# A new order of calls on all five engines of a fused attention and two-MLP kernel

### Which function is being tuned?

```python
for t in range(S):                                  # B=4, H=8, S=768, D=48
    cur = np.einsum('bhd,bhe->bhde', u[None] * kt, vt)
    y[:, :, t] = np.einsum('bhd,bhde->bhe', rt, state + cur)
    state = wt[:, :, :, None] * state + np.einsum('bhd,bhe->bhde', kt, vt)
...
h = x @ w_in                                        # 3072 x 384 x 1024
e = np.exp(h - np.max(h, axis=-1, keepdims=True))
solu = h * (e / (np.sum(e, axis=-1, keepdims=True) + 1e-09))
ln = (solu - mu) / np.sqrt(var + 1e-06) * g_ln
y1 = ln @ w_out                                     # 3072 x 1024 x 384
...
r = np.maximum(y1 @ w_in2, 0.0)                     # 3072 x 384 x 2048
out = (r * r) @ w_out2                              # 3072 x 2048 x 384
```

### Which lines change?

Only the five tables of places are changed, on all five engines and for all seven kinds of turn; the functions and the instructions that they issue stay as they are. For the tables 5 and 6 of the tensor engine the orders read like this (`S` a half level of scores, `b` a bonus, `H` a half of `hidden1`, `U` up, `D` down, `ln` a layernorm transpose, `K` `k_natural`, `R` `read_state`, `O` `output`, `St` `state_step`, `N` a third of `narrow1`):

The diff, cut to the tensor engine's first table and its last two:

```diff
 PE_AT = [
-    {"level": ((3, 0), (4, 6), (5, 9), (8, 11), (10, 13), (12, 14)), "bonus": (2, 7), "k_natural": 15, "output": 16, "state": 17, "read_state": 1},
+    {"level": ((0, 3), (1, 6), (7, 8), (9, 10), (11, 12), (13, 14)), "bonus": (4, 5), "k_natural": 15, "output": 16, "state": 17, "read_state": 2},
...
-    {"level": ((1, 2), (6, 11), (10, 14), (16, 15), (23, 22), (24, 25)), "bonus": (5, 7), "k_natural": 31, "output": 34, "state": 38, "read_state":
-     33, "hidden1": ((4, 9), (18, 19)), "ln": (27, 35), "narrow": (39, 41, 42), "up": (3, 8, 12, 21, 26, 29, 32, 37), "down": (0, 13, 17, 20, 28, 30,
-     36, 40)},
-    {"level": ((1, 0), (5, 3), (9, 10), (12, 11), (19, 21), (20, 22)), "bonus": (6, 4), "k_natural": 30, "output": 33, "state": 41, "read_state": 32,
-     "hidden1": ((7, 8), (17, 18)), "ln": (28, 36), "narrow": (38, 39, 40), "up": (2, 14, 16, 24, 26, 29, 34, 37), "down": (13, 15, 23, 25, 27, 31,
-     35, 42)},
+    {"level": ((6, 4), (7, 8), (13, 15), (14, 16), (24, 23), (26, 25)), "bonus": (5, 9), "k_natural": 31, "output": 35, "state": 38, "read_state":
+     33, "hidden1": ((0, 11), (19, 20)), "ln": (27, 34), "narrow": (39, 40, 41), "up": (1, 3, 10, 17, 22, 28, 32, 37), "down": (2, 12, 18, 21, 29,
+     30, 36, 42)},
+    {"level": ((0, 2), (4, 5), (9, 10), (11, 12), (20, 19), (21, 22)), "bonus": (3, 1), "k_natural": 30, "output": 35, "state": 37, "read_state":
+     33, "hidden1": ((6, 8), (17, 18)), "ln": (31, 34), "narrow": (39, 40, 41), "up": (7, 13, 15, 24, 26, 28, 32, 38), "down": (14, 16, 23, 25, 27,
+     29, 36, 42)},
 ]
```

More of the change, by code:

```diff
@@ L50 @@
 SP_AT = [
[L51 to L62, removed]
+    {"load_w": 7, "load_odd": 0, "load_k": 2, "repack": 6, "load_r": 3, "load_v": 8, "load": {5: 1, 6: 4, 7: 5, 8: 9}},
@@ new lines @@
+    {"load_w": 3, "load_odd": 2, "load_k": 7, "repack": 4, "load_r": 1, "load_v": 8, "keep": {8: 6}, "load": {9: 0, 10: 5}},
+    {"load_w": 6, "load_odd": 10, "load_k": 14, "repack": 13, "load_r": 12, "load_v": 16, "keep": {9: 2, 10: 4, 11: 7, 12: 8, 14: 11, 13: 17},
+     "load": {11: 0, 12: 1, 13: 3, 14: 5, 15: 9, 16: 15}},
+    {"load_w": 18, "load_odd": 9, "load_k": 17, "repack": 19, "load_r": 14, "load_v": 20, "keep": {15: 1, 16: 3, 17: 6, 18: 7, 21: 11, 19: 12, 20:
+     15, 22: 16}, "load": {17: 0, 18: 2, 19: 4, 20: 5, 21: 8, 22: 10, 23: 13}, "load_w2": {16: 21}},
@@ new lines @@
+    {"load_w": 3, "load_odd": 12, "load_k": 13, "repack": 10, "load_r": 0, "load_v": 15, "keep": {23: 4}, "load_w2": {17: 1, 18: 2, 19: 5, 20: 6,
+     21: 7, 22: 8, 23: 9, 25: 11, 24: 14, 26: 16}},
+    {"load_w": 6, "load_odd": 11, "load_k": 10, "repack": 8, "load_r": 9, "load_v": 12, "store": 2, "load_w2": {3: 0, 4: 1, 5: 3, 6: 4, 7: 5, 8:
+     7, 9: 13, 10: 14}},
+    {"load_w": 7, "load_odd": 0, "load_k": 3, "repack": 9, "load_r": 12, "load_v": 8, "load_w2": {11: 1, 12: 2, 13: 4, 14: 5, 15: 6, 16: 10, 17:
+     11, 18: 13}},
@@ L71 @@
-    {"level": ((3, 8), (5, 9), (12, 13), (14, 15), (21, 23), (22, 24)), "bonus": (4, 10), "k_natural": 31, "output": 34, "state": 37, "read_state":
-     33, "hidden1": ((1, 6), (17, 18)), "ln": (29, 36), "narrow": (39, 40, 41), "up": (2, 7, 11, 20, 25, 28, 30, 38), "down": (0, 16, 19, 26, 27, 32,
-     35, 42)},
-    {"level": ((4, 2), (9, 3), (13, 14), (16, 15), (23, 21), (24, 22)), "bonus": (8, 5), "k_natural": 31, "output": 34, "state": 38, "read_state": 33,
-     "hidden1": ((7, 11), (19, 20)), "ln": (30, 36), "narrow": (39, 40, 41), "up": (0, 6, 12, 18, 25, 28, 32, 37), "down": (1, 10, 17, 26, 27, 29, 35,
-     42)},
@@ new lines @@
+    {"level": ((4, 1), (6, 3), (11, 10), (13, 12), (14, 16), (15, 17)), "bonus": (5, 2), "k_natural": 19, "output": 22, "state": 26, "read_state":
+     21, "hidden1": ((0, 7), (8, 9)), "ln": (18, 20), "narrow": (23, 24, 25)},
+    {"level": ((7, 4), (9, 6), (15, 23), (16, 24), (21, 27), (22, 28)), "bonus": (8, 10), "k_natural": 32, "output": 35, "state": 38,
+     "read_state": 34, "hidden1": ((0, 2), (17, 19)), "ln": (33, 36), "narrow": (39, 40, 41), "up": (1, 3, 5, 13, 20, 25, 30, 37), "down": (14, 11,
+     12, 18, 26, 29, 31, 42)},
@@ new lines @@
+    {"level": ((4, 7), (9, 8), (13, 14), (16, 15), (21, 22), (23, 24)), "bonus": (5, 6), "k_natural": 31, "output": 34, "state": 37, "read_state":
+     33, "hidden1": ((1, 2), (18, 19)), "ln": (29, 35), "narrow": (39, 40, 41), "up": (3, 10, 12, 20, 26, 28, 30, 36), "down": (0, 11, 17, 25, 27,
+     32, 38, 42)},
+    {"level": ((4, 1), (6, 2), (11, 13), (12, 14), (20, 21), (22, 23)), "bonus": (3, 5), "k_natural": 30, "output": 35, "state": 38, "read_state":
+     34, "hidden1": ((8, 10), (19, 24)), "ln": (31, 36), "narrow": (39, 40, 41), "up": (0, 7, 15, 17, 25, 28, 32, 37), "down": (9, 16, 18, 26, 27,
+     29, 33, 42)},
@@ L83 @@
 ]
 DVE_AT = [
[L85 to L101, removed]
@@ L102 @@
-    {"bonus": (2, 0), "carry": ((3, 1), (6, 5), (9, 8), (19, 13), (24, 18), (34, 30)), "w_products": 4, "scores": ((7, 10), (11, 12), (20, 17), (23,
-     21), (28, 29)), "output": 40, "state": 45, "x_low": 46, "max": (14, 26), "gate": (16, 31), "variance": (25, 35), "normalise": (32, 36), "ln_low":
-     (39, 41), "square": (15, 22, 27, 33, 37, 38, 42, 43), "y_low": 44},
+    {"bonus": (0, 2), "carry": ((1, 6), (4, 8), (7, 12), (11, 16), (17, 21), (10, 26)), "w_products": 3, "scores": ((9, 13), (15, 19), (18, 20),
+     (22, 24), (23, 25)), "output": 30, "state": 32, "x_low": 34, "piece": {0: 14, 1: 27, 2: 28, 3: 29, 4: 31, 5: 33}, "masks": 5},
@@ new lines @@
+    {"bonus": (1, 0), "carry": ((4, 3), (7, 6), (10, 11), (15, 13), (18, 21), (32, 33)), "w_products": 5, "scores": ((9, 8), (19, 20), (22, 26),
+     (23, 28), (24, 29)), "output": 37, "state": 41, "x_low": 40, "max": (12, 16), "gate": (17, 27), "variance": (25, 31), "normalise": (30, 34),
+     "ln_low": (35, 36), "y_low": 42, "piece": {6: 2, 7: 14, 8: 38, 9: 39}},
+    {"bonus": (0, 1), "carry": ((2, 3), (6, 7), (10, 14), (19, 21), (24, 31), (41, 42)), "w_products": 5, "scores": ((13, 23), (15, 25), (20, 30),
+     (22, 32), (29, 37)), "output": 46, "state": 48, "x_low": 50, "max": (8, 27), "gate": (16, 35), "variance": (33, 39), "normalise": (40, 43),
+     "ln_low": (44, 47), "square": (9, 11, 17, 28, 34, 38, 49, 51), "y_low": 52, "piece": {10: 4, 11: 12, 12: 18, 13: 26, 14: 36, 15: 45}},
@@ new lines @@
+    {"bonus": (0, 1), "carry": ((2, 3), (8, 7), (13, 12), (20, 19), (27, 26), (44, 42)), "w_products": 5, "scores": ((10, 15), (16, 17), (22, 25),
+     (24, 28), (35, 34)), "output": 49, "state": 53, "x_low": 52, "max": (14, 32), "gate": (21, 38), "variance": (29, 39), "normalise": (36, 43),
+     "ln_low": (47, 50), "square": (9, 18, 30, 37, 41, 45, 48, 51), "piece": {16: 4, 17: 6, 18: 11, 19: 23, 20: 31, 21: 33, 22: 40, 23: 46}},
+    {"bonus": (0, 2), "carry": ((1, 3), (7, 5), (11, 10), (15, 12), (17, 21), (32, 37)), "w_products": 4, "scores": ((6, 13), (8, 14), (18, 20),
+     (23, 25), (26, 27)), "output": 40, "state": 43, "x_low": 45, "max": (16, 31), "gate": (22, 34), "variance": (28, 36), "normalise": (30, 38),
+     "ln_low": (39, 41), "square": (9, 19, 24, 29, 33, 35, 42, 44), "y_low": 46},
@@ new lines @@
+    {"bonus": (0, 1), "carry": ((2, 3), (6, 5), (9, 10), (15, 16), (25, 23), (31, 30)), "w_products": 4, "scores": ((12, 11), (14, 13), (21, 19),
+     (26, 24), (35, 34)), "output": 41, "state": 45, "x_low": 46, "max": (17, 28), "gate": (20, 32), "variance": (27, 37), "normalise": (29, 38),
+     "ln_low": (40, 42), "square": (8, 18, 22, 33, 36, 39, 43, 44), "take_block": 7},
+    {"bonus": (1, 0), "carry": ((2, 3), (5, 7), (9, 11), (15, 13), (27, 16), (29, 23)), "w_products": 4, "scores": ((10, 6), (12, 8), (20, 24),
+     (21, 25), (28, 35)), "output": 40, "state": 43, "x_low": 44, "max": (14, 30), "gate": (18, 32), "variance": (22, 36), "normalise": (26, 37),
+     "ln_low": (39, 41), "square": (17, 19, 31, 33, 34, 38, 42, 45), "y_low": 46},
@@ L105 @@
 ]
 ACT_AT = [
[L107 to L111, removed]
@@ L112 @@
-    {"side": ((0, 5), (14, 20), (23, 29)), "right": ((3, 4), (9, 7), (15, 12), (18, 21), (22, 27)), "place": (28, 33), "level5": (31, 34),
-     "k_natural": 36, "output": 39, "x_high": 42, "exp": (10, 24), "squares": (16, 32), "ln_high": (35, 40), "narrow": (41, 43, 45), "relu": (1, 8,
-     13, 17, 25, 30, 38, 44), "y_high": 46, "piece": {10: 2, 11: 6, 12: 11, 13: 19, 14: 26, 15: 37}},
-    {"side": ((1, 3), (13, 11), (17, 20)), "right": ((4, 2), (8, 9), (14, 12), (16, 19), (24, 25)), "place": (30, 29), "level5": (31, 36),
-     "k_natural": 39, "output": 41, "x_high": 43, "exp": (15, 28), "squares": (21, 34), "ln_high": (37, 42), "narrow": (45, 46, 47), "relu": (7, 10,
-     23, 27, 32, 35, 40, 44), "piece": {16: 0, 17: 5, 18: 6, 19: 18, 20: 22, 21: 26, 22: 33, 23: 38}},
@@ L118 @@
-    {"side": ((8, 2), (11, 7), (19, 20)), "right": ((0, 1), (3, 5), (6, 9), (13, 10), (21, 16)), "place": (26, 23), "level5": (27, 25), "k_natural":
```

(42 more changed lines are left out.)

### Where does the old version spend its time?

How to read it: one execution, slowest core, us unless ns; L and a number is a source line. 1 busy time by engine, 2 the same in 40 slices (tenths; PEclk the granted TensorE clock), 3 DMA queues, 4 the chain that set the end, 5 groups by cost and what they waited for, 6 DMA issues and landing times.

```text
span 793.5 us, 25802 instructions
## 1 busy us (share of the span) xinstructions
PE 749.8 (95%) x10624; PEld 634.6 (80%) x10624; DVE 494.6 (62%) x1075; ACT 445.3 (56%) x967; POOL 158.0 (20%) x242
## 2 busy tenths in 40 slices
PE   2669989999999999999999999999999999999997
PEld 2549778778897888888788888788888788888886
DVE  6795986866658657647747646755746852543333
ACT  5786875765656736644745645664664672433322
POOL 5342240231321312211312120321320310000000
PEclk9988999999999999999999999999999999999999
DMA  6606725945543560632542543534354333344652
GB/s 177 216 23 196 257 71 198 331 185 198 192 147 121 194 220 34 241 138 89 201 163 90 179 161 127 200 112 143 103 193 146 120 121 126 119 159 143 212 192 91
DMA packets 34021, 125.54 MB, mean 158 GB/s; under 512 B 5104, under 2 KB 10608, under 8 KB 33904
## 3 DMA queue, kind: packets, MB, share of 16 engines
q1 hardware_dynamic: 33264, 123.13, 44.4%
q10 hardware_dynamic: 640, 0.75, 0.4%
HBM read 105.39 MB, written 17.30 MB: 155 GB/s over the span
## 4 chain that ended last, share of the span: by engine, by line
PE 81%; DMA 6%; DVE 5%; ACT 4%; issue 3%; SPq 2%; DVEq 0%; ACTq 0%
PE hid L667 24%; PE acc L684 23%; PE flex L648 11%; PE flex L617 10%; PE flex L547 4%; PE flex L631 3%; DMA w<-split_w 2%; PE flex L587 2%; PE flex L574 2%; PE flex L562 1%; ACT att L1056 1%; ACT r_right L1056 1%; PE flex L598 1%; SPq L405 1%; DVE r_t L839 1%
## 5 line engine op out<-in xcount | busy, mean ns | idle before, releaser
L667 PE MATMUL hid<-y_hi,w 128*128 128x512 f32 (+1 forms) x624 | 202.6, 382 | 1.6 <-DMA w<-split_w 0.8
L684 PE MATMUL acc<-g_hi,w 128*128 128x512 f32 (+1 forms) x624 | 199.9, 380 | 1.9 <-DVE g_lo L928 1.3
L1291 POOL TENSOR_TENSOR k_t<-k_t,w_up 128x256 f32<-128x256 f32 x120 | 86.2, 734 | 296.0 <-PE flex L547 253.6
L924 DVE TENSOR_TENSOR act<-act 128x512 f32<-128x512 f32 (+1 forms) x104 | 70.0, 673 | 113.4 <-ACT g_hi L1056 113.2
L667 PEld LDWEIGHTS hid<-y_hi,w 128*128 128x128 f32 x624 | 115.0, 188 | 25.2 <-DMA w<-split_w 2.2
L684 PEld LDWEIGHTS acc<-g_hi,w 128*128 128x128 f32 x624 | 114.9, 188 | 24.3 <-issue 2.1
L1056 ACT ACTIVATE r_right<-r_t 64x256 f32<-64x256 f32 x240 | 100.1, 417 | 34.9 <-DVE r_t L839 31.8
L667 PE MATMUL hid<-y_lo,w 128*128 128x512 f32 (+1 forms) x312 | 116.7, 374 | 0.0
L684 PE MATMUL acc<-g_lo,w 128*128 128x512 f32 (+1 forms) x312 | 116.7, 374 | 0.0
L1056 ACT ACTIVATE act<-hid 128x512 f32<-128x512 f32 (+1 forms) x104 | 58.6, 564 | 97.7 <-PE hid L667 97.2
L648 PE MATMUL flex<-ln_hi,out_hi 128*128 128x256 f32 x288 | 81.6, 283 | 0.0
(11 more groups left out here) (114 smaller groups left out, 1200.3 us busy)
## 6 DMA issues: line engine op xcount, KB each, us to landing
w<-split_w SPq DMA_DIRECT2D x88, 768.0 KB, 4.5
split_w<-w SPq DMA_DIRECT2D x16, 768.0 KB, 6.0
r_t<-in_rT SPq DMA_DIRECT2D x11, 512.0 KB, 6.7
w_t<-in_wT SPq DMA_DIRECT2D x11, 512.0 KB, 5.2
k_t<-in_kT SPq DMA_DIRECT2D x11, 512.0 KB, 6.4
v_n<-in_vN SPq DMA_DIRECT2D x12, 384.0 KB, 3.9
out<-o_stage SPq DMA_DIRECT2D x5, 768.0 KB, 4.3
o_stage<-in_w2in SPq DMA_DIRECT2D x16, 192.0 KB, 3.7
```

What stands on the lines that cost most here:

```text
L667: last = mm(hid[:, cols], w2[:, step % RING, w, k * P:(k + 1) * P], y[:, k, cols], start=n == 0, stop=n == len(terms) - 1)
L684: last = mm(acc[:, d, cols], w2[:, step % RING, w, rows], gx[:, step % 2, cols], start=j == 0 and n == 0, stop=j == final and n == 2, skip ...
L924: e.tensor_tensor(act[:, step % 2, cols], act[:, step % 2, cols], act[:, step % 2, cols], ALU.mult).then_inc(g_ready, 1)
L1291: e.tensor_tensor(halves(k_t[K_BUF[l + 1]][:, half(h)], l)[:, :, 0, :], left, right_w, ALU.mult).then_inc(k_ready[h], 1)
```

### How long did it take before?

| | before |
|---|---|
| median of 3 runs, us | 794.82 (793.86 to 796.51) |
| span of the profiled execution, us | 793.5 |
| PE busy (matmul) | 749.8 us, 95% |
| VectorE busy | 494.6 us, 62% |
| ScalarE busy | 445.3 us, 56% |
| GpSimd busy | 158.0 us, 20% |
| share of PE in the chain that ended last | 81% |
| mean granted TensorE clock | 0.994 |

### Did it help?

The edit cost 2.9% of the run time.

| | before | after |
|---|---|---|
| median of 4 runs, us | 795.27 (793.86 to 796.51) | 818.83 (814.43 to 821.65) |
| ratio to before, 95% interval | | 1.0291 (1.0253 to 1.0328) |
| profiled execution: device time, span, us | span 793.5 | 816.26, 814.5 |
| PE busy (matmul) | 749.8 us, 95% | 754.3 us, 93% |
| VectorE, ScalarE, GpSimd busy, us | 494.6, 445.3, 158.0 | 512.3, 442.7, 170.2 |

The new order is slower, by 23.6 us between the medians; the forecast was 791 us, between 784 and 798. In the profiles the span grew by 21.0 us, and the idle time of the tensor engine (span less busy time) by 16.5 us, from 43.7 to 60.2 us.

What follows compares the result with a forecast made beforehand. The prediction took the tensor engine to bound the kernel past the first turns. From 794.8 us it took 3.4 us for fewer runs of scores and 0.5 us for the ramp: about 791 us, between 784 and 798.

Steps and rivals of the forecast that it cites:

- There a new order can't win by removing waits: Past the first turns: tensor engine busy 79.62 of 80 us between 440 and 520 us, so no gain from removing waits.
- 14 fewer runs of scores, 0.24 us each, 3.4 us in all: Tables 2 to 6: fewer runs of scores between large products, each costing about 0.24 us to leave; 3.4 us saved.
- The ramp, half a microsecond gained: First 50 us, 23 us of idle tensor time: first half of the heads goes first; half a microsecond or so gained.
- the first wait, for the odd columns of r: In the first 50 us: one wait of 9.4 us within the 23 us of idle tensor time.
- The strongest way to the other side, 799 us by waits at `hidden1` in each late turn: Seven late turns: later `output` and scores needed sooner leave 1 us of waiting each, ramp loses 1 us; near 799 us.
- The second layernorm transpose: Between products with state and with v: parting them can cost as much as the transposes' lost runs save; taken for zero.

### Why was the prediction wrong?

The forecast was faster, 791 us; measured were 818.83 us against 795.27 us. The main cause, in the later turns (a turn is one of the passes of the kernel over a chunk of 64 steps): the tensor engine ran out of fetched instructions inside the longer runs of small products. It stopped for 6.26 us in turn 4 and 3.63 us in turn 6 at the start of a new 16 KB block of 256 instructions, went on 1.3 to 1.6 us after that block had landed, and then had 5 us of work at the lower clock each time; these two turns lost 6.7 and 6.8 us of the 21.1 us between the two traces. That blocks of instructions do this, and not the order as such, was shown with the order of before: 80 tiny products more in the first turn, which move the block starts by 160 instructions, made it 24 us slower (819.47 us), and 256 more, which move them by two whole blocks and so leave them where they were, 11.5 us (807.18 us). Part of both is the time of the added products themselves, 4.4 and 9.6 us in the first turn; between the turns 5 and 10 the first kernel lost 12.4 us and the second nothing. In the kernel after, the tables of the later turns make some 11 us of the 23.6: with those of before put back on all engines and the new first three turns kept, it took 807.01 us. The rest is the ramp, the first three turns. What was not shown is the way back: with the long runs broken by a large product the kernel still took 818.31 and 820.15 us, since waits for operands came in place of the holes that went, and some holes stayed.

**"There a new order can't win by removing waits."** True, and the wrong question: it can lose by making some. The prediction read a tensor engine that is busy 79.62 of 80 us as one whose cost is the sum of its products. What it left out, a cost put at nothing without a reason, was how fast the products use up instructions: 256 of them, 128 small products with their weight loads, in 1.25 us, where the next block came 1.8 to 6.4 us after the block before it had been entered. The trace of before had the sign of it, in holes of 0.7 to 1.4 us marked "issue" in the middle of runs, the longest with a packet that landed 6.1 us after the block before was entered; the prediction has no term for them.

**14 fewer runs of scores, 0.24 us each, 3.4 us in all.** This saving is there. From the `narrow1` of turn 6 to that of turn 11 the kernel after gained 0.2 us on before although it had 3.8 us of holes at block starts (1.73, 0.40 and 1.64 us) that before had not: about 4 us in five turns, an estimate, where eight runs fewer at 0.24 us would be 1.9 us. In the same stretch the `up`, `down` and `hidden1` products, read from start to start, took 214.5 us before and 212.9 us after, with the hole of 1.64 us in it. So the term was, by this estimate, rather too small. What failed is the step from it to the time: the same grouping made the runs of 192 small products, 384 instructions, in which a whole block can lie, and it stopped in the first runs of the turns 3 to 6, in the second run of turn 9 and just behind the first of turn 11.

**The ramp, half a microsecond gained.** It lost 7.4 us. The first part was seen rightly: the first wait, for the odd columns of r, fell from 9.4 to 7.1 us. But `hidden1` now stands before the scores at the head of turn 1, and there the engine waited 2.57 us for `x_lo`, its input from VectorE, where before it did 64 score products first and waited 0.21 us. Waits for `att` from ScalarE (3.3 us, 1.3 us before at the longest), for `att` from VectorE (2.9 us) and for the normalised rows (2.4 us) came on top. The clock had a part as well: it was granted at the lower level from 45.2 to 52.1 us, where before it stayed at the higher from 40.5 to 54.2 us, and the 27 products of the second half of `hidden1` took 9.0 us instead of 6.5. With the runs broken by a half of `hidden1` in the later tables, putting back the first three tables of before cut the delay against the kernel before at turn 2 from 8.1 to 0.7 us and the time from 818.31 to 811.13 us. So the kernel after loses in the ramp by waits for other engines and by the lower clock; its holes at block starts up to turn 3 sum to 3.8 us, those of before to 3.5 us. With the later tables of before the ramp made 12.6 us, and there the holes up to turn 3 sum to 9.0 us; that kernel so has some 5.5 us of them more than before.

**The strongest way to the other side, 799 us by waits at `hidden1` in each late turn.** Not that way: past the ramp no wait of `hidden1` for its input stands in the trace. The second layernorm transpose, now between the products with the state and with v, was put at zero, and that is nearly so: from the `narrow1` of turn 6 to that of turn 10 the transposes took 7.4 us instead of 6.4, and the products with the state 4.2 instead of 4.8.

What stays open is the share of the clock. It was at the lower level behind both large holes, and not behind those of 1.6 to 2.0 us at 146, 524 and 641 us; an estimate from the nine products that took 3.36 and 4.14 us instead of 2.10, and what stands next to them, is 2 to 3 us for each of the two.

### What carries over to other kernels?

Small matmuls cost instructions as well as time: before grouping them, work out how long 256 instructions of the engine last in the longest run and compare that with the time in which blocks of instructions land in the same trace, under the same data traffic, and the 1.2 to 1.6 us until the engine went on here. A hole marked "issue" in the middle of a run whose operands are all there is the sign to look for, and moving all instructions by part of a block, against a whole one, tells it from a wait; how many instructions the edit adds, and what they cost, has to be counted in the trace. In a ramp, what can run at once should not be put behind what has to wait for other engines.

### What did the runs show of the hardware?

The instructions of the tensor engine came in packets of 16,384 bytes, one block ahead of the block in use, and a packet took 0.9 to 2.0 us. Over the eight traces of this case, past 80 us, a packet started 1.0 us (median of 241) after the block before was entered where the DMA engines were busy for under 10% of the 2.5 us from there, and 3.3 us (median of 115) where they were busy for over 85%; in the longest hole, with data transfers on 90.6% of the DMA engines, it was 5.4 us. Single packets lie far from these medians. The engine went on 1.2 to 1.6 us after the landing in all holes over 1 us but one (0.6 us). The Trainium skill, "Runtime: NRT & Kernel Launch", section "Instruction fetch mechanics", says that instructions are streamed in 16 KiB blocks of 256, and that "The cost of crossing a 16 KiB boundary is one DMA tail-bump, mostly hidden"; the size agrees with the packets here, and hidden it was in the kernel before from 290 us to 500 us, but not in a run of small products, where a crossing took up to 6.5 us.

A kernel's time can hang on where its instructions lie: the same order took 795.66, 819.47 and 807.18 us with 0, 80 and 256 tiny products more at its start. Not all of that is the blocks: the added products held the engine for 4.4 and 9.6 us, and the kernels were 6.1 and 8.1 us behind at turn 1. From there to turn 12 the first lost 16.5 us more, the second 4.4 us.

Small products into the same 32 rows of an accumulator bank were slow: the added ones followed one another every 53 ns at the lower clock and every 32 ns at the higher, where 64 score products, which go to four blocks of 32 rows in turn, followed one another every 13 ns at the lower clock and every 9 ns at the higher. That the rows make the difference was not tested.
